# Fused linear attention and two expert layers: leaf loads as 16 lanes of two pieces, scores placed ahead of loads, leaf products on VectorE

### What is the reference?

```python
def _attn_ref(q, k, v, f_logit):                     # (4, 8, 768, 48) each
    B, H, S, D = q.shape
    f = 1.0 / (1.0 + np.exp(-f_logit))
    state = np.zeros((B, H, D, D), dtype=np.float32)
    for t in range(S):
        state = f[:, :, t, :, None] * state + np.einsum('bhd,bhe->bhde', k[:, :, t], v[:, :, t])
        y[:, :, t] = np.einsum('bhd,bhde->bhe', q[:, :, t], state)

def _moe_ref(x, w_in, w_out):                        # x (3072, 384), w_in (384, 2048)
    h = x @ w_in
    g = np.where(h >= 1, h, np.where(h <= -1, 0.0, (h + 1) ** 2 / 4.0))
    return g @ w_out

def _moe2_ref(x, w1, w2, w3, w_out):                 # w1, w2 (384, 1024), w3 (1024, 1024)
    return (((x @ w1) * (x @ w2)) @ w3) @ w_out

def reference(...):
    x = attn_out.transpose(0, 2, 1, 3).reshape(B * S, H * D)
    return _moe2_ref(_moe_ref(x))
```

### What does the change do?

The loads of f, k and q stay at 8 DMAs for a unit, of the same bytes and the same row length, but each now covers 16 partitions with two pieces of a row each, where it covered 32 partitions (two groups of 16) with one piece. For the unit loaded first the two sides already went on two queues, and still do. The leaf scores of a unit are placed ahead of the loads of f and k of the next. For all units after the first, the nine leaf products go from GpSimd to VectorE. Some places in the lists move by a few positions.

```diff
         MAIN_AT = {
-            None: (26, 27, 28, 29, -4, -4, -3, -3, -4, -2, -2, -1, -1, 1, 5, 9, 12, 12, 15, 15, 14, 19, 16, 18, 22, 24,
-                   1, 1, 5, 5, 9, 9),
+            None: (26, 27, 28, 29, -4, -4, -3, -3, -4, -2, -2, -1, -1, 2, 6, 9, 12, 12, 15, 15, 14, 19, 16, 18, 22, 24,
+                   2, 2, 6, 6, 9, 9),
...
         LEAF_AT = {
-            None: (8, 8, 11, 11, 11, 11, 15, 15, 19, 19, 19, 19, 13, 13, 14, 17, 18, 20, 21, 22, 23, 14, 18, 23),
+            None: (8, 8, 11, 11, 11, 13, 15, 15, 18, 18, 20, 20, 12, 12, 13, 16, 16, 19, 19, 21, 21, 14, 17, 22),
             0: (3, 4, 5, 5, 5, 6, 8, 8, 10, 10, 10, 10, 11, 11, 11, 11, 12, 16, 18, 20, 22, 7, 9, 10),
-            1: (14, 20, 24, 24, 24, 24, 33, 33, 40, 40, 40, 40, 28, 30, 31, 36, 38, 44, 46, 48, 50, 32, 39, 51),
+            1: (14, 20, 24, 24, 24, 29, 33, 33, 40, 40, 45, 45, 28, 28, 30, 36, 37, 43, 44, 47, 48, 32, 39, 51),
         }
-        ON_VECTOR_FIRST, ON_VECTOR = (0, 1, 2, 3, 4), ()
+        ON_VECTOR_FIRST, ON_VECTOR = (0, 1, 2, 3, 4), tuple(range(9))
...
                 wait(eng, "scaled_k", u, SPANS.index(c))
+                if u == 0 and not on_vector(u, n):
+
+                    wait(eng, "scaled_f", u, len(SPANS))
...
         def load_leaf(eng, u, t, to, name, sides=(0, 1)):
-            lanes = CUT // LANE
-            for half in range(2):
-                for a in range(2):
-                    for s in sides:
-                        pair = half * PAIRS // 2
-                        at_ = u % THIRDS * CUT
-                        src = t[batch_of(u, s, pair), 2 * pair:2 * pair + PAIRS, at_:at_ + CUT, :].rearrange("(i a) (p j) d -> a i p (j d)", a=2, j=LANE)
-                        eng.dma_start(to[(s * PAIRS + pair) * lanes:(s * PAIRS + pair + PAIRS // 2) * lanes, a * ROWS // 2:(a + 1) * ROWS // 2],
-                                      src[a]).then_inc(sems[name], 16)
+            for pair in range(PAIRS):
+                for s in sides:
+                    lane = (s * PAIRS + pair) * (CUT // LANE)
+                    at_ = u % THIRDS * CUT
+                    src = t[batch_of(u, s, pair), 2 * pair:2 * pair + 2, at_:at_ + CUT, :]
+                    eng.dma_start(to[lane:lane + CUT // LANE, :].rearrange("p (a n) -> p a n", a=2),
+                                  src.rearrange("a (p j) d -> p a (j d)", j=LANE)).then_inc(sems[name], 16)
...
             keep_leaf(1)
+            place_leaf(1)
             load_f(2)
             load_k(2)
-            place_leaf(1)
             for u in range(2, UNITS):
                 if u > 2:
                     store(u - 3)
                 load_q(u)
                 keep_leaf(u)
+                place_leaf(u)
                 if u + 1 < UNITS:
                     load_f(u + 1)
                     load_k(u + 1)
-                place_leaf(u)
                 load_rows(u)
```

### What does the profiler show before the change?

One profiled execution on the slowest core, in us unless ns is written; L12 is line 12 of the kernel. 1 busy time (PEld: TensorE's weight loads), 2 busy tenths in 40 slices (PEclk: granted clock), 3 DMA queues, 4 the chain that ended last, 5 costly groups with the idle time before them and its releaser, 6 DMA issues.

```text
span 1175.4 us, 19780 instructions
## 1 busy us (share of the span) xinstructions
PE 928.8 (79%) x8468; PEld 779.9 (66%) x8468; DVE 502.9 (43%) x731; ACT 372.6 (32%) x687; POOL 143.6 (12%) x109
## 2 busy tenths in 40 slices
PE   3035576835798488857877689999999999999997
PEld 3035576634576367645665578787888888888886
DVE  1363465238735563446534764433542222221311
ACT  0122123512253134332433244335642222222221
POOL 1020241005300350024200430000000000000000
PEclk7567679958998789887989799999999999999999
DMA  1420154220013001300130021005020101101011
GB/s 46 150 77 35 55 181 139 61 55 1 9 55 68 27 1 52 76 28 1 40 85 32 1 35 40 2 1 195 21 81 1 54 1 54 54 1 27 1 28 27
DMA packets 73351, 55.77 MB, mean 47 GB/s; under 512 B 53040, under 2 KB 61744, under 8 KB 72752
## 3 DMA queue, kind: packets, MB, share of 16 engines
q1 hardware_dynamic: 72856, 53.33, 15.2%
q10 hardware_dynamic: 408, 1.18, 0.3%
HBM read 41.81 MB, written 12.68 MB: 46 GB/s over the span
## 4 chain that ended last, share of the span: by engine, by line
PE 49%; SPq 19%; DVE 12%; issue 10%; DMA 7%; ACT 3%; DVEq 0%; ACTq 0%
SPq L515 11%; PE bank L1410 9%; PE bank L1409 9%; PE bank L1408 9%; PE bank L1152 6%; PE bank L1153 6%; PE bank L1154 6%; SPq L569 4%; SPq L542 3%; DVE g_lo L998 2%; DMA first_q<-in_q_dram 2%; DVE leaf_scores L887 2%; DVE state L971 1%; DVE gated L993 1%; PE bank L1086 1%
## 5 line engine op out<-in xcount | busy, mean ns | idle before, releaser
L1152 PE MATMUL bank<-g_hi,w_out_hi 128*128 128x512 f32 x288 | 125.2, 435 | 50.1 <-DVE g_lo L998 50.1
L772 ACT ACTIVATE g_hi<-gated 128x512 fp32r<-128x512 f32 x96 | 60.7, 632 | 240.2 <-DVE gated L993 240.2
L1378 DVE TENSOR_TENSOR product<-bank,a_copy 128x512 f32<-128x512 f32 x48 | 33.2, 692 | 226.0 <-PE bank L1410 226.0
L1152 PE MATMUL bank<-x_hi,w_in_hi 128*128 128x512 f32 x288 | 120.3, 418 | 9.7 <-DVE gated L993 7.6
L1153 PE MATMUL bank<-g_lo,w_out_hi 128*128 128x512 f32 x288 | 119.7, 416 | 0.0
L1154 PE MATMUL bank<-g_hi,w_out_lo 128*128 128x512 f32 x288 | 119.6, 415 | 0.0
L1153 PE MATMUL bank<-x_lo,w_in_hi 128*128 128x512 f32 x288 | 115.6, 402 | 0.0
L1154 PE MATMUL bank<-x_hi,w_in_lo 128*128 128x512 f32 x288 | 115.4, 401 | 0.0
L1408 PE MATMUL bank<-y_hi,w_hi 128*128 128x512 f32 x288 | 113.7, 395 | 0.0
L1409 PE MATMUL bank<-y_lo,w_hi 128*128 128x512 f32 x288 | 113.6, 395 | 0.0
L1410 PE MATMUL bank<-y_hi,w_lo 128*128 128x512 f32 x288 | 113.6, 394 | 0.0
(11 more groups left out here) (125 smaller groups left out, 1602.6 us busy)
## 6 DMA issues: line engine op xcount, KB each, us to landing
v_rows<-in_v_dram SPq DMA_DIRECT2D x96, 48.0 KB, 2.3
middle<-middle_out SPq DMA_DIRECT2D x6, 768.0 KB, 4.5
f_raw<-in_f_logit_dram SPq DMA_DIRECT2D x44, 96.0 KB
w_rows<-in_moe_w_dram SPq DMA_DIRECT2D x8, 512.0 KB, 13.4
kq_raw<-in_k_dram SPq DMA_DIRECT2D x40, 96.0 KB
kq_raw<-in_q_dram SPq DMA_DIRECT2D x40, 96.0 KB
out_dram<-out_rows SPq DMA_DIRECT2D x10, 384.0 KB, 4.2
w_in_raw<-in_moe_w_in_dram SPq DMA_DIRECT2D x3, 1024.0 KB, 8.5
```

The source lines that it names most:

```text
L772: nc.scalar.activation(g[0][:, i % RING], gt[:, i % GATED], ACT.Copy).then_inc(sems["g_hi"], 1)
L1152: nc.tensor.matmul(o, w[0], b[0], start=first, stop=False)
```

### How fast was the old version?

| | us |
|---|---|
| time, median of 2 runs | 1181.08 (1177.03 to 1185.13) |
| profiled execution | 1177.08 |
| its span | 1175.4 |
| busy TensorE (PE) | 928.8 (79%) |
| busy VectorE (DVE) | 502.9 (43%) |
| busy ScalarE (ACT) | 372.6 (32%) |
| busy GpSimd (POOL) | 143.6 (12%) |
| chain that ended last | PE 49%, SyncE's queue (SPq) 19%, DVE 12%, issue 10%, DMA 7%, ACT 3% |

### What was expected?

Where the change acts, transfers and VectorE's list bound the kernel, not TensorE's work. Start some 40 us, rounds nearly 70, products zero, clock 10 against new limit 10: 1181 less about 110, 1070 us; 8 in 10 between 1030 and 1125.

### What happened to the run time?

Faster: a run takes 13.4% less time than it did.

The kernel after took 1022.24 us (median, 1020.72 to 1023.75) against 1181.08 us, a ratio of 0.8655 with a 95% interval of 0.8516 to 0.8794: faster by 159 us. The prediction had the direction, but its 1070 us and its range from 1030 us were too slow.

A forecast was written before the change was run, and what follows sets the result against it.

The forecast's parts named there:

- The main cause: Loads of f, k and q: 16 lanes outermost spread each over all engines, from about two of 16, landing a few us after last issue.
- the start: Landing after last issue of first q, unit 1's f and k: 3 to 5 us each kept, about 20 + 9 + 10 saved.
- The rounds: VectorE's waits for q and scores: 17 us less a round, nearly 70 us over four rounds.
- The scores' wait: VectorE's 7.4 us wait in every round goes, because placing comes ahead of 16 loads.
- The products on VectorE: Nine products add 8 us of VectorE a round; what GpSimd slowed there gets it back; counted as zero.
- TensorE's clock: TensorE: clock stays higher with shorter gaps, 10 us gained in all.
- the set-off: TensorE's own work sets in as the new limit: about 10 us, against the 10 us from its clock.
- The way to the other side: Loads stay slow, nine products lengthen four rounds by 8 us each: 1185 us; no own chance (within 2% 0.07, slower 0.03).

### Why was the prediction right in its cause and wrong in its size?

(A unit is one of six portions of 512 tokens. Units 0 and 1 are loaded at the start, before the first expert matmul; units 2 to 5 are loaded one in each of four rounds. "Placing" is the transfer that brings a unit's leaf scores back from DRAM.)

**The main cause.** The kernel became 159 us faster because every load of f, k and q had run on two of the 16 DMA engines, and now runs on all. With the new form of load alone it took 1031.7 us against 1180.4 us, 149 of the 159 us; with the old form put back in the new kernel it took 1152.3 us. The prediction had named this mechanism, from a DMA share of 0.14 at 53 GB/s during a load, and it held: during the first loads the share rose to 1.03 and the rate to 217 GB/s. A load cut to 8 partitions ran on 8 engines, at a share of 0.53 and 206 GB/s.

**The step that failed: the start, sized at 20 + 9 + 10, some 40 us.** The prediction took the times from last issue to landing of three loads (first q, f of unit 1, k of unit 2) and left 3 to 5 us of each. The last 10 us belong to k of unit 2, which is loaded in the first round, so the start proper had been given 29 us. It gave 69: with the new load for the first two units alone the kernel took 1113.7 us, 68.8 us less. What was left out are the issues that stood in the queues behind a slow load, and the waits of the engines that the three transfers do not show:

- The first use of q on VectorE moved from 49.8 to 16.6 us, by 33.2 us, where 20 had been forecast. The wait behind the last issue was 25.3 us, but that issue itself ended at 27.8 us in place of 6.3.
- f of unit 1 had been given 9 us, from a transfer of 13.5 us in the chain. VectorE in fact stood for 20.9 us there, because ScalarE, next in turn, was waiting for f; with the new load it stands for 0.7 us. The 8 issues of k of unit 1 ahead of it in SyncE's queue had taken 9.1 us, and 4.5 now; the 16 of v 18.6 us, and 14.1 now.
- q of unit 1 had not been counted. VectorE's wait for it fell from 16.1 to 6.2 us.

These three are 33.2 + 20.2 + 9.9 = 63.3 of the 68.0 us by which the first matmul of the experts came earlier with the new load alone (123.4 in place of 191.4 us).

**The rounds were sized rightly.** They had been given 10 us for unit 2's k, and nearly 70 us for four rounds, each with VectorE's wait for q (13.5 us, of which 3 stay) and its wait for the scores (7.4 us, which goes). With the new load for units 2 to 5 alone the kernel took 1101.3 us, 81.1 us less. The rounds themselves, measured to the start of ScalarE's first emptying of a unit's results (`middle_out`), the first one from the first expert matmul:

| | forecast gain, us | before, us | new load for units 2 to 5, us | gain, us |
|---|---|---|---|---|
| first round | 10 + 17 | 156.7 | 132.9 | 23.8 |
| second | 17 | 121.8 | 105.9 | 15.9 |
| third | 17 | 123.2 | 105.9 | 17.3 |
| fourth | 17 | 123.2 | 105.9 | 17.3 |

In the last three the two waits were what the prediction had read, 13.4 to 13.6 and 6.5 to 7.8 us. In the first they were not, so that its total came out near in part by luck: the wait for q was 3.0 us and the wait for the scores 27.0 us, which fell to nothing and 7.5, and beside the latter ScalarE stood 13.9 us for k. SyncE's queue shows why: 8 slow issues of unit 2's k, 14.8 us, and 8 placings, 13.9 us, stood in it ahead of the scores. In that first round before:

```profile
212.88 5.36 SPq L515 DMA_DIRECT2D f_raw<-in_f_logit_dram  x8
218.42 14.84 SPq L515 DMA_DIRECT2D kq_raw<-in_k_dram  x8
233.35 13.91 SPq L569 DMA_DIRECT2D scores<-leaf_kept  x8
```

**The scores' wait went, but not by the order.** The prediction let this wait go because placing comes ahead of the 16 loads of f and k. Alone that order was worth 19.4 us (1161.0 us). The new load takes nearly the same wait away without it (48.6 to 7.5 us in all), since 16 issues of about 0.42 us delay the placing by 7 us and not by 20. With the old order put back in the new kernel it took 1029.2 us, 7 us more, which is within the uncertainty of the two.

**The products on VectorE were taken as zero.** VectorE's busy time indeed did not move. But with the products and the moved places alone the kernel took 1155.3 us, 25 us less. With only the products back on GpSimd in the new kernel it took 1031.5 us against 1022.2 us. So what order and products add beyond the new load is 10 us together, and the sum of the measured parts is 69 + 81 + 10 = 160 us, where 29 + 80 + 0 had been forecast. The start is 40 of the 50 us that were missing.

**TensorE's clock.** It had been given 10 us, set off by 10 us for TensorE's own work as the new limit. TensorE's busy time fell by 18.6 us with the new load alone (928.8 to 910.2) for the same matmuls. The 69 and 81 us were measured on whole kernels, so they hold this already and it cannot be added to them. No run separates it, nor the set-off; that the rounds gained what their waits had given fits a net of nothing.

**The way to the other side** (the load split in another manner than by its outermost run, so that it stays slow and the kernel takes 1185 us) did not happen: loads whose outermost run is 2, 8 and 16 kept 2, 8 and 16 engines busy.

### What carries over to other kernels?

Where the DMA share during a load is a small even part of the whole (0.13 is two engines of 16), look at the outermost run of both access patterns before anything else; a reordering of the same bytes was worth 149 us here. Price a slow load by all that stands behind it in its queue and by the engines' waits, not by the transfer's own length in the chain: the rounds, priced by VectorE's waits, came out within a few us each, and the start, priced by three transfers, was short by 40 us. A change of order and a change of speed at the same queue do not add up (19 us for the order alone, at most some 10 once the loads are fast): price the second after the first.

### What did the runs show of the hardware that was not expected?

- Beyond 8 engines the loads of 3 KB rows gained next to nothing: 52 GB/s at two engines, 206 at a share of 0.53 with 8-partition DMAs, 217 at 1.03 with 16-partition DMAs. Right behind them with the new load alone, in 17 to 26 us, four copies of weights, of 0.5 to 1.5 MB each, ran together with k and v of unit 1, at a much higher rate with the engines no busier:

```profile
17.00:26.00 9.00, 1.70 (x8) 1.30 (x8) 8.73 (x12) 1.19 (x2) 0.00 (x0) 0.55 0.96 338
```

- An issue on SyncE's queue took 0.61 us in the old form (the median; behind slow loads up to 8.1 us), 0.42 us with 16 partitions, and 0.30 us with 8. Median ns, old form, then 16 partitions, then 8:

```profile
L515 SPq DMA_DIRECT2D f_raw<-in_f_logit_dram x44: 612/613/846, 0.8 to 573.7; - x44
```

```profile
L513 SPq DMA_DIRECT2D f_raw<-in_f_logit_dram x44: 394/423/1666, 0.8 to 443.4; - x44
```

```profile
L516 SPq DMA_DIRECT2D f_raw<-in_f_logit_dram x88: 273/299/422, 0.8 to 464.1; - x88
```

- Loads of half the size on the same number of engines cost the kernel 20 us more (1052.1 against 1031.7 us), though they land sooner each (2.0 against 3.3 us from issue for f). VectorE's waits for q rose from 14.9 to 24.4 us and for the scores from 7.5 to 13.5 us: that fits the queue's time for twice the issues, not the landing, as what the engines waited for.
